# Attention step of a fused kernel: half of the decayed keys on GpSimd, and the leading scan moved behind the masks

## The diff under test

GpSimd makes the keys of pairs 2 and 3, VectorE those of pairs 0 and 1. VectorE's step becomes masks, leading, y_T, decays, diagonal, keys. GpSimd's step becomes keys, the first half of the products, scaled, the second half of the products; its wait on `kd_done` is gone. A new semaphore, `kp_done`, tells TensorE that GpSimd's half is there, and tells VectorE that `rest` may be overwritten.

```diff
@@ gpsimd @@
+            def keys(b, c):
+
+                n, s = b * CH + c, c % SLOTS
+                loaded(pool, b, c)
+                ready(pool, rest_done, n)
+                ready(pool, rk_done, n)
+                nc.gpsimd.tensor_tensor(k_raw[s][:, 2:4, :], k_raw[s][:, 2:4, :], rest[c % 3][:, 2:4, 1:Q],
+                                        ALU.mult).then_inc(kp_done, 1)
+
...
             def step(b, c, more):
                 n = b * CH + c
+                if more >= 2:
+                    keys(*after(*after(b, c)))
                 if more >= 4:
                     far = after(*after(*after(*after(b, c))))
                     loaded(pool, *far)
                     free(pool, dp_done, n + 4, SLOTS)
-                    ready(pool, kd_done, n + 2)
                     products(*far, 0)
+                if more >= 2:
+                    scaled(*after(*after(b, c)))
+                if more >= 4:
                     ready(pool, dp_done, n + 1)
                     products(*far, 1)
-                if more >= 2:
-                    scaled(*after(*after(b, c)))
-
+
+            keys(0, 0)
             scaled(0, 0)
             whole(0, 1)
+            keys(0, 1)
             scaled(0, 1)
@@ vector @@
-                nc.vector.tensor_tensor(k_raw[s], k_raw[s], rest[c % 3][:, :, 1:Q], ALU.mult).then_inc(kd_done, 1)
+                nc.vector.tensor_tensor(k_raw[s][:, 0:2, :], k_raw[s][:, 0:2, :], rest[c % 3][:, 0:2, 1:Q],
+                                        ALU.mult).then_inc(kd_done, 1)
...
                 if more >= 2:
-                    keys(*after(*after(b, c)))
+                    leading(*after(*after(b, c)))
                 ready(dve, y_done, n)
...
                     if c:
                         ready(dve, st_done, update(b, c - 1))
+                    ready(dve, kp_done, n)
                     decays(*after(*after(*after(b, c))))
                 if more >= 1:
                     diagonal(*after(b, c))
                 if more >= 2:
-                    leading(*after(*after(b, c)))
+                    keys(*after(*after(b, c)))
@@ tensor, transpose_k and scores @@
                 ready(pe, kd_done, n)
+                ready(pe, kp_done, n)
```

More of the change, by code:

```diff
@@ L316, in build @@
         kd_done = sem("kd_done")
+        kp_done = sem("kp_done")
         rk_done = sem("rk_done")
@@ L583, in _ @@
         def _(pool):
-            for x in (rp_done, rk_done, yg_done):
+            for x in (rp_done, rk_done, kp_done, yg_done):
                 pool.sem_inc(x, LEAD)
@@ L1422, in transpose_k @@
                 ready(pe, kd_done, b * CH + c)
+                ready(pe, kp_done, b * CH + c)
                 if c < CH - 1:
```

## The program it belongs to

```python
for t in range(S):
    kt, vt, rt, wt = (k[:, :, t], v[:, :, t], r[:, :, t], w[:, :, t])
    cur = np.einsum('bhd,bhe->bhde', u[None] * kt, vt)
    y[:, :, t] = np.einsum('bhd,bhde->bhe', rt, state + cur)
    state = wt[:, :, :, None] * state + np.einsum('bhd,bhe->bhde', kt, vt)
```

## The kernel as it stood

| what | us |
|---|---|
| time, median of 3 runs | 710.36 (710.26 to 712.03) |
| profiled execution, its own time | 710.75 |
| profiled execution, span | 709.0 |
| TensorE busy over the span | 681.5 (96%) |
| VectorE busy over the span | 504.9 (71%) |
| GpSimd busy over the span | 171.5 (24%) |
| VectorE's first scan starts at | 4.70 |
| last masks (line 806) start at | 148.39 |

### Its profile

How to read it: one execution, slowest core, us unless ns; L and a number is a source line. 1 busy time by engine, 2 the same in 40 slices (tenths; PEclk the granted TensorE clock), 3 DMA queues, 4 the chain that set the end, 5 groups by cost and what they waited for, 6 DMA issues and landing times.

```text
span 709.0 us, 14217 instructions
## 1 busy us (share of the span) xinstructions
PE 681.5 (96%) x4957; PEld 582.5 (82%) x4957; DVE 504.9 (71%) x758; ACT 350.6 (49%) x672; POOL 171.5 (24%) x218
## 2 busy tenths in 40 slices
PE   5989898999999999999999999999999999999998
PEld 4777777778999999998778788888788888878886
DVE  6999999977767777787788666666766665564443
ACT  2324243421655555565557545555665555554433
POOL 8644444313664554423231000000000000000000
PEclk9999999999999999999999999999999999999999
DMA  8988888154566666637731142300015011003111
GB/s 338 372 307 299 293 292 297 69 205 145 165 258 232 230 222 228 198 127 156 115 100 56 67 68 51 53 31 24 23 67 112 27 30 35 22 23 123 55 46 55
DMA packets 62670, 99.57 MB, mean 140 GB/s; under 512 B 35554, under 2 KB 48542, under 8 KB 57380
## 3 DMA queue, kind: packets, MB, share of 16 engines
q1 hardware_dynamic: 52576, 83.47, 37.2%
q10 hardware_dynamic: 7236, 9.67, 3.9%
q0 software_dynamic: 2816, 5.88, 2.7%
HBM read 82.51 MB, written 17.32 MB: 141 GB/s over the span
## 4 chain that ended last, share of the span: by engine, by line
PE 76%; DVE 11%; issue 5%; ACT 2%; DMA 2%; POOL 2%; ACTq 1%; DVEq 0%; POOLq 0%
PE psum L1584 17%; PE psum L1586 17%; PE psum L1585 17%; PE psum L1668 15%; PE psum L1489 3%; DVE attention L770 3%; DVE attention L789 2%; DMA wm_raw<-wm_in_dram 1%; DVE attention L806 1%; PE psum L1438 1%; DVE attention L797 1%; PE psum L1501 1%; PE psum L1448 1%; PE psum L1580 1%; PE psum L1419 1%
## 5 line engine op out<-in xcount | busy, mean ns | idle before, releaser
L1584 PE MATMUL psum<-g_hi,wo_hi 128*128 128x512 f32 x288 | 112.3, 390 | 0.0
L1586 PE MATMUL psum<-g_hi,wo_lo 128*128 128x512 f32 x288 | 112.2, 390 | 0.0
L1585 PE MATMUL psum<-g_lo,wo_hi 128*128 128x512 f32 x288 | 112.2, 389 | 0.0
L1027 DVE TENSOR_TENSOR g_lo<-c_sb,g_hi 128x512 fp32r<-128x512 f32 x96 | 66.6, 693 | 60.0 <-ACT g_hi L1289 59.8
L1289 ACT CAST g_hi<-c_sb 128x512 fp32r<-128x512 f32 x96 | 59.7, 621 | 60.5 <-DVE c_sb L1021 31.1
L1668 PE MATMUL psum<-xs_hi,wa_hi 128*128 128x512 f32 x176 | 69.2, 393 | 1.7 <-DVE c_sb L1078 1.1
L1668 PE MATMUL psum<-xs_lo,wa_hi 128*128 128x512 f32 x176 | 68.6, 390 | 0.0
L1668 PE MATMUL psum<-xs_hi,wa_lo 128*128 128x512 f32 x176 | 68.6, 390 | 0.0
L1584 PEld LDWEIGHTS psum<-g_hi,wo_hi 128*128 128x128 f32 x288 | 54.1, 188 | 11.9 <-issue 0.7
L1586 PEld LDWEIGHTS psum<-g_hi,wo_lo 128*128 128x128 f32 x288 | 54.1, 188 | 11.2
L1585 PEld LDWEIGHTS psum<-g_lo,wo_hi 128*128 128x128 f32 x288 | 54.1, 188 | 11.2
(11 more groups left out here) (196 smaller groups left out, 1561.8 us busy)
## 6 DMA issues: line engine op xcount, KB each, us to landing
experts<-w_in_dram SPq DMA_DIRECT2D x17, 1536.0 KB, 7.1
attention<-wrkv_dram SPq DMA_DIRECT2D x24, 1024.0 KB, 5.7
wm_raw<-wm_in_dram SPq DMA_DIRECT2D x48, 192.0 KB, 2.4
attention<-wrkv_dram SPq DMA_DIRECT2D x24, 260.0 KB, 2.9
wm_raw<-wm_in_dram SPq DMA_DIRECT2D x16, 384.0 KB, 3.5
xa_dram<-attention ACTq DMA_DIRECT2D x24, 192.0 KB, 2.6
xb_dram<-attention ACTq DMA_DIRECT2D x24, 192.0 KB, 2.9
x_in<-xb_dram SPq DMA_DIRECT2D x20, 192.0 KB, 5.2
```

The lines of the kernel that those rows point to most:

```text
L1027: nc.vector.tensor_tensor(g_lo[:, u % 3, :], c_sb[:, u % 4, :], g_hi[:, u % 3, :].bitcast(F32), ALU.subtract).then_inc(glo_done, 1)
L1584: pe.matmul(dst, a_hi, b_hi, start=first, stop=False)
L1585: pe.matmul(dst, a_hi, b_lo, start=False, stop=False)
L1586: return pe.matmul(dst, a_lo, b_hi, start=False, stop=last)
```

## Expected

VectorE was taken to bound the attention stage at 5.72 us a step, TensorE next at 5.48. Steps of 5.5 us, 0.2 us less over some 20 steps, save 4 us: 710.36 - 4 gives 706.3 us, range 704.2 to 710.0.

## On the chip

Slower: a run takes 1.5% more time than it did.

With the change the kernel takes 721.33 us (median of 4 runs, 720.37 to 722.27) against 710.88 us (median of 4 runs, 710.26 to 712.03). The ratio is 1.0147, with a 95% interval of 1.0134 to 1.0161: about 10.5 us slower. The profiled execution has a span of 719.9 us against 709.0 us.

The account below looks back on a forecast made before the run.

Parts of the forecast that it names:

- VectorE sets the pace of the attention stage: Attention stage: one step from masks to masks lasts 5.72 us, with VectorE idle for only about 0.14 us of it.
- half the keys free 0.27 to 0.3 us of VectorE: VectorE's attention step: half of a 0.71 us key product goes; a fixed part per instruction makes it not 0.36 us.
- the cost of the meeting of the two engines: Attention step, scans and keys beside GpSimd's multiplications: a third to two thirds of 0.31 us paid in each step.
- the 0.14 us of idle time ahead of y_T: Attention step, between the end of the keys and y_T: the leading scan now fills this VectorE wait, taking away 0.14 us.
- TensorE would take over the pace at 5.48 us a step: Attention stage: TensorE's products with the masked scores stand 5.48 us apart, so a step gives back at most 0.24 us.
- the start keeps its length: Start of the kernel: its length was expected to stay unchanged.
- the later stages move with the end of the attention: Stages behind the attention: they keep their length, and the end moves with them.
- The way to the other side: Attention steps: both scans and half product stretched by 0.31 us each, steps 6.2 us, kernel about 720 us; slower chance 0.12.

## Looking back

### Why the prediction was wrong

The forecast was 706.3 us, 4 us faster, with a range of 704.2 to 710.0. The change took 721.33 us, 10.5 us slower.

The main cause: the change puts GpSimd's multiplications in time beside VectorE's instructions that read two inputs from SBUF, and the two kinds exclude each other for the length of whole instructions. The multiplication of the receivers (`scaled`, 1.18 us on GpSimd) had run beside the masks, which read PSUM. With the leading scan moved forward it starts beside y_T and is still running when the decays scan comes, which then takes 1.84 us instead of 1.22. With GpSimd's work moved back to places beside the masks, y_T and the diagonal, and everything else of the change kept, the kernel took 712.24 us instead of 721.33, and the step 5.82 us instead of 6.18. The meeting alone costs time without the change, too: one more GpSimd multiplication of 128x256 in each step of the kernel before, with a result that nobody reads, made it 7.5 us slower (718.35 us), and a memset in its place, which reads nothing, 1.6 us (712.48 us).

Point by point:

- That VectorE sets the pace of the attention stage, with almost no idle time in a step of 5.72 us, was right. The mean of the steps was 5.77 us.
- That half the keys free 0.27 to 0.3 us of VectorE was right for the instruction by itself: 0.45 us against 0.71 where GpSimd kept away. In the changed kernel the half took 0.71 us in the mean, because it waits for GpSimd. In the old order, where it does take 0.45 us, VectorE only waited 0.40 us for TensorE behind it, and the kernel took 713.25 us, 0.36% more than before. So the old order had no use for the freed time. Whether the new order has is open: the half of the keys on VectorE never took less than 0.7 us in the mean there, as GpSimd stood in its way in every run.
- The step that failed is the cost of the meeting of the two engines. It was put at a third to two thirds of 0.31 us in each step, 0.31 being the excess of one scan at the kernel's start (1.53 us against 1.22), and read as a stretching by a shared path. It is a wait for the rest of the other engine's instruction. That scan of 1.53 us was one as well: it started at 11.21, while a GpSimd multiplication ran from 10.93 to 11.65, and ended 1.09 us behind it. The size of the wait is therefore set by how much of that instruction is left and not by a percentage: 0.62 us for the decays scan, about 0.26 us for the keys, 2.8 us once. The trace of the kernel before showed it plainly at 8.75 us, where a decays scan took 2.21 us and ended 1.09 us behind the end of `scaled` (9.87); the prediction took the mildest case for the rule.
- With the measured sizes the sum comes near. A step of 5.77 us, less the 0.14 us of idle time ahead of y_T, plus 0.62 us for the decays scan, with the keys no cheaper than before, gives 6.25 us; 6.18 was measured, 0.41 us more than before in each of 18 steps, 7.4 us in all.
- That TensorE would take over the pace at 5.48 us a step was not put to the test: in every run the steps in the middle of the attention stayed above 5.7 us.
- That the start keeps its length failed. GpSimd had lost its wait for VectorE's keys, came 2 us late out of its first products, and then ran the multiplications of two steps without a pause. The leading scan waited through four of them, 4.02 us instead of 1.22, and the third unit's masks came 2.9 us later.
- That the later stages move with the end of the attention was right: 10.4 us later at the start of the routing, 10.9 us at the end of the profiled execution.
- The way to the other side that the prediction named, scans and keys stretched in each step, with 6.2 us a step and 720 us for the kernel, is what happened, within 0.02 us a step. Its parts were not: the leading scan was not stretched in the steady steps (1.22 us), the decays scan by double the 0.31 us and the keys by about 0.26 us. That the parts add up to nearly the same 0.9 us is luck. A kernel slower by over 0.3% was given a chance of 12%.

Two rival causes fell. The first is the split of the keys: with the change's order but the keys whole on VectorE the kernel took 724.11 us, more than with the split. The second is that y_T, coming later, keeps TensorE waiting: in that run VectorE's scan was again stretched, to 1.82 us, and with the order kept but GpSimd's work moved in time all but 1.3 us of the loss was gone. How the 9.1 us that this gave back divide between `scaled`, the keys and the products was not tried one by one.

### What to carry to other kernels

Before work moves between VectorE and GpSimd, or either's order changes, write down for each step which VectorE instructions read two inputs from SBUF, and lay GpSimd's SBUF-reading instructions beside the others, those with an input from PSUM. Here GpSimd had 2.64 us of multiplications in a step before, and VectorE 2.6 us of instructions from PSUM; half of the keys made it 3.37 us, and in the best placement that was tried the decays scan still took 1.46 us instead of 1.22. A wait that looks superfluous (here GpSimd's on VectorE's keys) may help to hold the two apart. A duration in the profile can be a wait: compare it with the shortest of its kind, and look at what the other engine ended shortly before it did.

### What the runs showed of the hardware that had not been expected

- The exclusion is by whole instructions, for product scans too, and whoever starts first wins, here by as little as 0.04 us: a GpSimd product 0.04 us behind a scan took 1.70 us instead of 0.73, and the scan its 1.22.
- When GpSimd's multiplications follow each other without a wait, a waiting VectorE scan does not always get in behind the first: once it took 4.02 us instead of 1.22, behind four of them, with a fifth to follow. At the start of the kernel before, a scan got in behind the first of two (1.53 us). What decides it is not shown.
- A GpSimd memset of 0.85 us that started just behind a scan of 1.22 us was not held by it, and the scan was not stretched.
